# Routing step of a fused attention and MoE kernel: gate factors moved into the 0/1 tables, and the fill of the next expert tile moved within a tile

### Which function is being tuned?

```python
# attention over pooled queries: B=2, H=8, S=1152, D=64; 576 pooled queries
q_pool = q.reshape(B, H, S // 2, 2, D).mean(axis=3)
attn = softmax(1/sqrt(D) * q_pool @ k.T)
x = (attn @ v) -> [1152 tokens, 512]
# MoE: 8 experts, F=1024, each token to its best expert only
e_idx = argmax(x @ w_gate);  gate_w = softmax(x @ w_gate)[e_idx]
eom = sigmoid(x @ w_output_gate)
out[mask] = gate_w * eom[mask, e] * (relu(x[mask] @ w1[e]) @ w2[e])
# MLP: 512 -> 2048 -> 512
h = out @ w_in;  return (h * tanh(softplus(h))) @ w_out
```

### What does the change do?

The table `onehot` now holds the gain in place of 1, and TensorE multiplies it with unscaled rows. ScalarE alone scales rows, all nine tiles, into buffers of their own (`x_early`, `x_late`) for the scatter. The gain of a batch is worked out before its slots, for the first batch ahead of the last two copies of attention's output. Half of the first tile's product is issued while ScalarE copies the late logits, the rest and the second tile's ahead of the late ranks. In an expert tile the fill comes after two groups of second-layer products, behind `turn_y`, and its copy between the `w2` splits. The first loop bound is a constant.

```diff
+            firsts = {0: 0, 1: first_tile(1)}            # all engines
             for i in range(TPH):                          # GpSimd
-                if i < EARLY:
-                    pool.wait_ge(slots_ready, 1)
-                    pool.wait_ge(early_x_scaled, i + 1)
-                else:
-                    pool.wait_ge(slots_ready, 2)
-                    pool.wait_ge(x_scaled, i - EARLY + 1)
+                pool.wait_ge(slots_ready, 1 if i < EARLY else 2)
+                pool.wait_ge(x_scaled, i + 1)
                 pool.indirect_dma_start(slots_dram, ...,
-                                        x_tok[:, i, :], None).then_inc(xs_stored, 16)
+                                        x_out(i), None).then_inc(xs_stored, 16)
-            def place_first(t):                           # TensorE
+            def place_first(t, parts):
                 pe.wait_ge(onehot_ready, t + 1)
-                if t < EARLY:
-                    pe.wait_ge(early_x_scaled, t + 1)
-                else:
-                    pe.wait_ge(x_scaled, t - EARLY + 1)
-                for d in range(DT):
+                for d in parts:
             late_logits(DT - 1).then_inc(logits_done, 1)
+            place_first(0, (0, 2))
             pe.wait_ge(logits_copied, 2)
             ...
-            place_first(0)
+            place_first(0, (1, 3))
+            place_first(1, range(DT))
             late_ranks()
-            for t in range(1, TPH):
+            for t in range(2, TPH):
...
-                pe.wait_ge(stage_landed, 16 * t + 16)
-                pe.wait_ge(xs_copied, t + FILL_AHEAD)
-                fill_xs(t + FILL_AHEAD, fill_bank[0], stage)
                 turn_y(t)
                 for f in range(FT1):
+                    if f == FILL_AT:
+                        pe.wait_ge(stage_landed, 16 * t + 16)
+                        pe.wait_ge(xs_copied, t + FILL_AHEAD)
+                        fill_xs(t + FILL_AHEAD, fill_bank[0], stage)
...
             gates(0)                                      # ScalarE
+            act.wait_ge(gain_ready, 1)
+            scale(0)
             copy_last_d(1)
-            act.wait_ge(early_gain_ready, 1)
-            scale_early(0)
+            scale(1)
             copy_last_d(2)
-            scale_early(1)
+            scale(2)
             act.wait_ge(logits_done, 2)
             act.activation(logitT...).then_inc(logits_copied, 1)
-            for t in range(2, EARLY):
-                scale_early(t)
+            scale(3)
             gates(1)
+            act.wait_ge(gain_ready, 2)
+            for t in range(EARLY, TPH):
+                scale(t)
...
-                copy_xs(t + FILL_AHEAD, fill_bank[0], (t + FILL_AHEAD) % XS_RING)
                 x2_high(t)
                 for f in range(W2_RING, FT1):
+                    if f == W2_RING + FILL_AT:
+                        copy_xs(t + FILL_AHEAD, fill_bank[0], (t + FILL_AHEAD) % XS_RING)
                     w2_high(f)
...
                     for k in (GB - 2, GB - 1):            # VectorE
-                        end_group(k, it)
+                        invert_sums(k, it)
+                    pick(0)
+                    invert_gain(0)
+                    for k in (GB - 2, GB - 1):
+                        take_o(k, it)
...
             def mark(t):
-                dve.tensor_scalar(onehot[:, t, :], slot_iota[:, :], slot_f[:, t:t + 1], None, ALU.is_equal
-                                  ).then_inc(onehot_ready, 1)
+                dve.tensor_scalar(onehot[:, t, :], slot_iota[:, :], slot_f[:, t:t + 1], gain[:, t:t + 1],
+                                  ALU.is_equal, ALU.mult).then_inc(onehot_ready, 1)
...
             pick(1)
+            invert_gain(1)
             place(1)
-            gain_inverse(1)
-            then(dve.reciprocal(gain[:, EARLY:], gain_inv[:, EARLY:]))
+            dve.wait_ge(gain_ready, 2)
             for t in range(EARLY, TPH):
-                dve.tensor_scalar(x_tok[:, t, :], x_tok[:, t, :], gain[:, t:t + 1], None, ALU.mult
-                                  ).then_inc(x_scaled, 1)
                 mark(t)
```

More of the change, by code:

```diff
@@ L48, in build @@
     FILL_AHEAD = 1
+    FILL_AT = 2
     SLOT_TILES = N // P + NE - 1
@@ L62, in build @@
     AHEAD = 4
+    X_EARLY_IN = 9 * D * 4 + 512
     CHUNKS = N // CW
@@ L235, in build @@
         slot_idx = sb("slot_idx", [P, TPH], U32, top_at)
+        x_early = sb("x_early", [P, EARLY, D], F32, ring_at[3] + X_EARLY_IN)
+        x_late = sb("x_late", [P, TPH - EARLY, D], F32, ring_at[3])
         slots_dram = nc.dram_tensor("slots_dram", [DRAM_TILES * P, D], F32, kind="Internal").ap()
@@ L269, in build @@
         assert cursor[0] <= nc.sbuf_usable_end
+        assert kT_at <= ring_at[3] + X_EARLY_IN and ring_at[3] + (TPH - EARLY) * D * 4 <= kT_at
         assert kT_at <= small_from and small_at[0] <= kT_end
@@ L309, in build @@
         below_ready = sem("below_ready")
-        early_gain_ready = sem("early_gain_ready")
-        early_x_scaled = sem("early_x_scaled")
+        gain_ready = sem("gain_ready")
         x_scaled = sem("x_scaled")
@@ L481, in build, with x_out @@
         chunk_order = [(1, 2, 0), (0, 1, 2)]
+        def x_out(t):
+            return x_early[:, t, :] if t < EARLY else x_late[:, t - EARLY, :]
         def spread_in(f):
@@ L492, in first_tile @@
                 return eng.value_load(bounds[0:1, e:e + 1], min_val=0, max_val=SLOT_TILES)
-            firsts = {0: first_tile(0), 1: first_tile(1)}
+            firsts = {0: 0, 1: first_tile(1)}
             def look_ahead(e):
@@ L1003, in _ @@
                          ).then_inc(logits_turned, 1)
-            place_first(0)
+            place_first(0, (1, 3))
+            place_first(1, range(DT))
             late_ranks()
-            for t in range(1, TPH):
-                last = place_first(t)
+            for t in range(2, TPH):
+                last = place_first(t, range(DT))
             last.then_inc(xs_filled, 1)
@@ L1159, in gates, with scale @@
                 act.activation(both[:, tiles, 1, :], logits[n][:, :, NE:2 * NE], ACT.Exp, scale=-1.0).then_inc(gates_exp, 1)
-            def scale_early(t):
-                act.activation(x_tok[:, t, :], x_tok[:, t, :], ACT.Copy, scale=gain[:, t:t + 1]).then_inc(early_x_scaled, 1)
+            def scale(t):
+                act.activation(x_out(t), x_tok[:, t, :], ACT.Copy, scale=gain[:, t:t + 1]).then_inc(x_scaled, 1)
             def prep_copy(h, chunk, first, bank):
@@ L1365, in end_group, with invert_sums @@
             def end_group(k, it):
+                invert_sums(k, it)
+                take_o(k, it)
+            def invert_sums(k, it):
                 tiles = slice(groups[k][0][0], groups[k][0][-1] + 1)
@@ L1374, in end_group, with take_o @@
                 dve.reciprocal(rinv[:, tiles], rsum_g[:, tiles]).then_inc(rinv_done, 1)
-                dve.wait_ge(pv_done, done + 1)
+            def take_o(k, it):
+                dve.wait_ge(pv_done, GB * it + k + 1)
                 last = isinstance(it, int) and it == NIT - 1 and k == GB - 1
@@ L1468, in place, with invert_gain @@
                 dve.tensor_copy(slot_idx[:, tiles], slot_f[:, tiles]).then_inc(slots_ready, 1)
-            def gain_inverse(n):
+            def invert_gain(n):
                 tiles = slice(batches[n].start, batches[n].stop)
@@ L1473, in gain_inverse @@
                                               ALU.add, ALU.mult))
+                dve.reciprocal(gain[:, tiles], gain_inv[:, tiles]).then_inc(gain_ready, 1)
             def mark(t):
-                dve.tensor_scalar(onehot[:, t, :], slot_iota[:, :], slot_f[:, t:t + 1], None, ALU.is_equal
-                                  ).then_inc(onehot_ready, 1)
+                dve.tensor_scalar(onehot[:, t, :], slot_iota[:, :], slot_f[:, t:t + 1], gain[:, t:t + 1],
+                                  ALU.is_equal, ALU.mult).then_inc(onehot_ready, 1)
             dve.wait_ge(masks_ready, 3)
@@ L1495, in for_tiles @@
                 return spread_over(t, ROW_TILES, NE)
-            pick(0)
-            gain_inverse(0)
-            dve.reciprocal(gain[:, 0:EARLY], gain_inv[:, 0:EARLY]).then_inc(early_gain_ready, 1)
             place(0)
+            dve.wait_ge(gain_ready, 1)
             for t in range(EARLY):
```

### What did one profiled run look like?

The page is one execution under the profiler, slowest core; times in us unless marked ns, Lnnn a source line. Parts: engine busy times, 40 slices in busy tenths (PEclk is TensorE's granted clock), DMA queues, the critical chain, the costliest instruction groups (busy, mean ns, idle before and its releaser), DMA issues.

```text
span 711.2 us, 14872 instructions
## 1 busy us (share of the span) xinstructions
PE 681.7 (96%) x5207; PEld 601.9 (85%) x5207; DVE 509.8 (72%) x1193; ACT 408.2 (57%) x819; POOL 80.9 (11%) x115
## 2 busy tenths in 40 slices
PE   5999999999999999979999999999799999999995
PEld 5788888888888888779899899988799999999994
DVE  5767677767676766675666667576899988787773
ACT  4566575666566667525555656565666645445542
POOL 3312131404040300130000000000000000101001
PEclk9999999999999999989999999999999999999998
DMA  8567989796978610189980653042100000001001
GB/s 188 134 191 228 261 223 259 185 251 167 250 168 221 137 32 2 28 281 392 395 298 15 217 189 128 15 148 64 70 1 1 0 1 1 15 31 45 1 0 44
DMA packets 91095, 93.83 MB, mean 132 GB/s; under 512 B 41248, under 2 KB 65824, under 8 KB 90528
## 3 DMA queue, kind: packets, MB, share of 16 engines
q1 hardware_dynamic: 87280, 84.39, 41.1%
q10 hardware_dynamic: 2320, 4.00, 1.9%
q0 software_dynamic: 1440, 4.72, 1.7%
HBM read 59.80 MB, written 16.78 MB: 108 GB/s over the span
## 4 chain that ended last, share of the span: by engine, by line
PE 89%; DVE 4%; ACT 2%; another core or an unknown queue 2%; issue 1%; DMA 1%; POOL 0%; DVEq 0%; SPq 0%; ACTq 0%
PE score_banks L1035 13%; PE score_banks L1066 13%; PE turn L813 11%; PE pvT L794 11%; PE score_banks L1049 10%; PE score_banks L770 5%; PE score_banks L1083 5%; PE score_banks L771 5%; PE pvT L1083 4%; PE turn L1083 4%; PE turn L734 1%; DMA raw_k<-k 1%; PE turn L1022 1%; PE turn L1013 1%
## 5 line engine op out<-in xcount | busy, mean ns | idle before, releaser
L813 PE MATMUL turn<-ident,prob 128*128 128x128 f32 x648 | 110.8, 280 | 3.9 <-DVE x_tok L1386 1.7
L1333 DVE TENSOR_REDUCE nmax_part<-score_banks 128x1 f32<-128x768 f32 x72 | 69.0, 958 | 60.6 <-PE score_banks L771 47.0
L1035 PEld LDWEIGHTS score_banks<-xsT,w_slot 128*128 128x128 f32 x832 | 97.1, 196 | 5.2 <-issue 4.1
L1035 PE MATMUL score_banks<-xsT,w_slot 128*128 x832 | 97.5, 279 | 3.9 <-ACT xsT L1218 3.9
L813 PEld LDWEIGHTS turn<-ident,prob 128*128 128x128 f32 x648 | 76.6, 141 | 26.1 <-issue 13.5
L1121 ACT ACTIVATE prob<-score_banks,nmax 128x1152 f32<-128x1152 f32 x72 | 87.6, 1216 | 2.1 <-DVE nmax L1343 2.1
L1128 ACT ACTIVATE probT<-turn 128x384 f32<-128x384 f32 x72 | 35.4, 491 | 88.3 <-PE turn L813 88.3
L794 PE MATMUL pvT<-probT,v_sb 128*64 128x128 f32 (+1 forms) x1404 | 85.9, 269 | 0.0
L770 PE MATMUL score_banks<-kT,qT 128*128 128x384 f32 x192 | 80.0, 417 | 4.8 <-DVE qT L1362 4.5
L794 PEld LDWEIGHTS pvT<-probT,v_sb 128*64 128x64 f32 x1404 | 69.5, 137 | 11.9 <-issue 11.9
L1564 DVE TENSOR_TENSOR w_lo<-w_slot,w_hi 128x512 fp32r<-128x512 f32 x104 | 68.2, 687 | 3.0 <-ACT w_hi L1241 2.9
(11 more groups left out here) (237 smaller groups left out, 1389.5 us busy)
## 6 DMA issues: line engine op xcount, KB each, us to landing
w_slot<-moe_w SPq DMA_DIRECT2D x16, 2048.0 KB, 14.2
slots_dram<-zeros SPq DMA_DIRECT2D x8, 1472.0 KB, 11.3
raw_k<-k SPq DMA_DIRECT2D x16, 288.0 KB, 5.9
v_sb<-v SPq DMA_DIRECT2D x16, 288.0 KB, 4.4
w_in_sb<-moe_w_in SPq DMA_DIRECT2D x2, 2048.0 KB, 8.0
w_out_sb<-moe_w_out SPq DMA_DIRECT2D x2, 2048.0 KB, 9.5
kT<-k_hi SPq DMA_DIRECT2D x14, 288.0 KB, 4.2
kT<-k_lo SPq DMA_DIRECT2D x14, 288.0 KB, 5.1
```

What stands on the lines that cost most here:

```text
L813: last = pe.transpose(bank[:, j * P:(j + 1) * P], prob[:, s % 2, c * KC + j * P:c * KC + (j + 1) * P], ident[:, :])
L1035: last = pe.matmul(h1_bank[f % 4][:, 0:P], w1_e[:, d, f * P:(f + 1) * P], xsT[:, d, bass.ds((t % XS_RING) * P, P)], start=(d == 0), stop=( ...
L1333: dve.tensor_reduce(nmax_part[:, s, 0:1], scores[s % 2][:, lo:lo + 2, 0:KC], AX.XY, ALU.max, negate=True).then_inc(max_part, 1)
```

### How long did it take before?

| what | before |
|---|---|
| median of 3 runs | 709.54 us (707.97 to 711.58) |
| profiled execution | 712.92 us, span 711.2 us |
| TensorE busy | 681.7 us (96%) |
| VectorE busy | 509.8 us (72%) |
| ScalarE busy | 408.2 us (57%) |
| TensorE's share of the chain that ended last | 89% |

### What was expected?

TensorE was taken as the bound almost everywhere, so only routing idle and its low clock could give time. From 709.54 us, cases of 1.6 us (708) or 3 to 6 us (703.5 to 706.5) led to 706.3, range 702.3 to 709.8.

### Faster or slower?

Change in run time: -0.9%.

The changed kernel took 704.02 us (703.29 to 705.43, 5 runs) beside 710.75 us before (707.97 to 711.86, 5 runs), a ratio of 0.991 with a 95% interval of 0.9893 to 0.9927: 6.7 us faster. The changed kernel's time lies within the forecast range of 702.3 to 709.8 us; the point was 706.3 us. The forecast was made from 709.54 us, the median of the first three runs before. A ratio and its interval are worked out from all runs of both kernels, so they aren't quite the quotient of two medians.

What follows compares the result with a forecast made beforehand.

Steps and rivals of the forecast that it cites:

- The late choice moves up by 0.9 us: Routing: with the gain known earlier, ScalarE's last-rows copy moves up about 0.9 us; late choice, ranks and slots follow.
- The last 40 loads begin 1.6 us earlier: End of routing: TensorE's last 40 loads, begun at 304.14, start about 1.6 us earlier, ending near 307.1, not 308.7.
- 0.9 for the copy: Routing, ScalarE: the logits' last-rows copy starts about 0.9 us earlier, no longer behind a scaling of 0.72 us.
- 0.48 for one scaling: Routing, VectorE: the first late table follows the slots directly, no longer behind one scaling of 0.48 us.
- Behind them lies what I can't explain: After the last loads: xsT copied only at 311.9, releaser unnamed; TensorE waited 3.9 us, then clock 0.81 over 13 us.
- keeps its distance from the product: Copy to xsT ahead of the experts: it follows the products at unchanged distance; gain 1.6 us, 708 us.
- its releaser hangs on VectorE's tables or the scatter: Wait ahead of the experts: both end 2 to 3 us earlier; gap and clock drop shrink, 3 to 6 us off.
- it is pinned: Copy to xsT: held to its time by the DMA queues at 99% share; nothing gained.
- The shorter wait spares the drop of the clock, 2.5 us: First expert products: a smaller gap also shrinks the clock drop, 0.81 over 13 us, about 2.5 us lost.
- The expert tiles are zero, give or take 1 us: Expert tiles: moved fill frees ScalarE earlier but breaks TensorE's second layer again; zero, give or take 1 us over 13.
- the second break of the second layer: Expert tiles, slower side: second break costs 0.2 us in each of 13 tiles; with copy staying at 311.9, about 713 us.
- the case without and the case with a shorter wait: Wait ahead of the experts: copy keeping its distance gives 708 us; a shrinking gap and clock drop give 703.5 to 706.5.

### Why the prediction held, and which of its steps did not

The main cause of the gain: VectorE's routing tables ended 2.8 us earlier, and they, not the product that makes the first expert tile, set the time at which TensorE starts on the experts. Behind the tables VectorE gives the first tile's hidden banks free (`dve.sem_inc(h1_ready, 4)`), and TensorE stood waiting for that: 3.8 to 3.9 us before the change, 2.5 us with it. When that one increment alone was moved ahead of the tables in the old kernel, with ScalarE waiting for the tables instead, the first expert product came 2.4 to 2.6 us earlier (15.58 us behind attention's last copy, where it was 17.96 to 18.20 us in three profiles with this routing unchanged, and 18.40 in the first) and the kernel took 707.12 us for 710.23. With VectorE's scaling of five row tiles put back in the changed kernel, the start came 2.33 us later and the kernel took 707.35 us, a ratio of 0.996 to the kernel before in place of 0.991. With the first gain worked out late again, and so a scaling of 0.72 us on ScalarE ahead of its copy of the last rows, the start came 0.89 us later and the kernel took 706.12 us, a ratio of 0.9935. These are the two pieces that the change took from the path to the tables' end. Singly put back they add to 3.2 us, more than the 2.8 us that the whole change saved there. Most of the 0.4 us between lies in the new table itself, which multiplies by the gain: with VectorE's scaling between them, the five late tables start 0.67 us apart with the gain in them and 0.59 us without.

The gain of 6.7 us is then, by the profiles, 2.8 us from the earlier start, 1.5 to 2.6 us from the clock in the first expert tile, and 1.3 us from the other tiles. Timed singly, the routing part took the old kernel's 709.67 us to 706.38 and the part in the expert tiles to 708.19, 4.8 us in all; the rest up to 6.7 is no more than the intervals of these times allow, and the profiles show 0.5 us of it, told below.

"The late choice moves up by 0.9 us." Right in size: ScalarE's copy of the last rows for the logits moved from 3.16 to 2.23 us behind attention's last copy.

"The last 40 loads begin 1.6 us earlier." Right as a number, wrong as the path. The two terms that were named, 0.9 for the copy and 0.48 for one scaling, add to 1.4 only. The loads began 1.58 us earlier, and nothing waited for them. Between their end and the experts lay a wait for VectorE that took up any change: with the product in its old order, ending 0.40 us later, the start stayed and so did the time (15.37 us for 15.36; 702.95 us, ratio 0.9909). Beginning the product between the logit steps brought nothing that shows.

"Behind them lies what I can't explain." This was the weak step. The prediction put three cases beside each other: that the copy to `xsT`, the first tile's rows, keeps its distance from the product, that its releaser hangs on VectorE's tables or the scatter, or that it is pinned. The second gave the range 703.5 to 706.5, which holds the measured 704.02, since the real bound was the tables; but the copy itself hung on none of these. A second profile of the old kernel had it 0.04 us behind the product, and TensorE waited 3.8 us nevertheless. The wait table had named the copy because in that one execution it ended last: at 312.51 us, 0.3 us ahead of the first product and just behind the increment, which follows the start of this row:

```profile
312.48 0.48 DVE L1549 MEMSET y_sb<- 128x512 f32 x1 [0.17 <-DVE out_row_f L1547]
```

The row was at hand in the profile before and would have shown the second wait.

"The shorter wait spares the drop of the clock, 2.5 us." It did, in the changed kernel's profiles, behind waits of 2.49 and 2.50 us: the first expert tile took 13.65 us at a granted clock of 1.00, against 16.25 us before, with 0.81 over 13 us of it. But 2.5 us is what one execution lost; another of the same old kernel took 15.14 us for this tile, a loss of 1.5. The page "TensorE: Matmul & The Clock Gate" of the Trainium skill says (Part 1, "What's actually happening"), of a kernel's first products, that the same kernel has 6, 11 or 14 of them at the low clock, by the gate's phase when it starts. These two profiles show the same kind of difference in the middle of one kernel, with 16.25 and 15.14 us.

"The expert tiles are zero, give or take 1 us." Mis-sized. Tiles went from 13.66 to 13.55 us, 1.3 us over eleven, and the tile edits alone took the old kernel from 709.67 to 708.19 us, a ratio of 0.9972. There was a pause in every tile, at the fifth second-layer group, where TensorE waited for VectorE's split of `w2`: products 0.28 to 0.32 us apart in place of 0.23. The prediction had counted on the second break of the second layer to cost; what it costs doesn't show in the sum. Moving ScalarE's copy alone left tiles at 13.65 us and the time at 709.06 us (ratio 0.9989), so the gain needs TensorE's fill in the middle, which gives the split time. The later fill also spared the first tile 0.5 us: with the old tiles and the new routing it took 14.17 us, with a wait of 0.32 us for its rows.

So the forecast of 706.3 us was 2.3 us high: it stood between the case without and the case with a shorter wait, where the second came true, and left the tiles' 1.3 us out. The direction and the range held because one of the three cases was near the truth, not because the path had been found; in this the forecast had luck.

### What carries over to other kernels?

When a wait ends by an unnamed releaser, or by one that had just finished, list every semaphore that the waiting instruction needs and look where each is raised: here the plain increment behind some twenty-five small VectorE operations was the bound, and moving it (with one wait added on ScalarE) brought the start 2.4 to 2.6 us forward. Profile the same kernel twice before a gap in one trace is built upon. In a dense stage read the starts of the products rather than the table of waits: pauses of 0.05 to 0.09 us, two at a group boundary in every tile, were worth more than a microsecond in all.

### What did the runs show of the hardware?

Whether TensorE's clock was kept behind the wait ahead of the experts went by the length of the wait in these fourteen profiles. Behind waits of 0.9 to 2.50 us it stayed at 2.4 GHz (eight profiles, the changed kernel's at 2.49 and 2.50 us). Behind waits of 3.78 to 4.4 us it fell to 1.2 GHz for a stretch (five profiles; the first tile took 15.1 to 16.25 us). Behind 2.58 us, in one profile, it fell too, and the first tile took 15.28 us in place of 13.65. I read no bound from one such case; the same wait may go either way in another execution.

In one of two profiles of the old kernel, the semaphore that the last table product raises came 3.0 us after that product's modelled end (308.87 to 311.89 us), while TensorE's queue was idle or reading loop bounds. In the other, and in all later profiles, it came within 0.02 us. Its cause wasn't tried and stays open. It cost the start little, since the tables ended at about the same time: the first product began 0.34 us after the zeroing of `y_sb` began, where it is 0.20 us in the other profile.

Executions of unchanged code spread by some microseconds: attention's last copy came between 290.29 and 294.42 us over the profiles, and the part from the MLP's first product to the end took either 216.6 to 216.9 or 217.7 to 218.0 us. The granted clock goes with it: its mean over the first 25 us of this part is 0.93 in the ten short ones and 0.86 in the four long ones, and the kernel before and the changed one with banks freed early each have one of either kind. From this I'd estimate that medians of five runs of these kernels can't be read to better than about 1 us, but places within a profile, counted from a near fixed point, agreed to 0.01 us between executions of the changed kernel.
